# Bucket hash of a fused attention and MLP kernel: planes stationary in narrow column tiles, queries and keys streamed

## The chip, the cores and the metric

The kernel runs on one core of a Trainium2 chip. The metric is the device time in microseconds; lower is better. A profiled execution gives the span of the core's instructions and the trace that is quoted here.

## What is computed

Bucketed (LSH) attention over 2 x 8 heads of 768 tokens with 64 dimensions, then a spatial MLP and a channel MLP. What matters here is the hash of the attention:

```python
q_bits = (np.einsum('bhsd,dk->bhsk', q, proj) > 0)      # 6 planes
k_bits = (np.einsum('bhsd,dk->bhsk', k, proj) > 0)
q_bucket = np.sum(q_bits * powers, axis=-1)             # 0 to 63
k_bucket = np.sum(k_bits * powers, axis=-1)
mask = q_bucket[:, :, :, None] == k_bucket[:, :, None, :]
scores = np.where(mask, scale * q @ k.T, -1e9)
```

followed by a softmax and the product with v. The MLPs are not touched by the change.

## The kernel before

The five engines run programs of their own that meet at semaphores; every order below is written out by hand. The 16 heads are worked in pairs (`NP` = 8), and a pair in `TILES` = 12 steps of 128 queries. Step n (n % 6 is the tile in the head) does this:

- TensorE (`steps`, L551): scores of tile n + 2 (L494, L495, four matmuls of 384 columns), six transposes of the exponentials of tile n (L525) into banks 4 and 5, then the product by V of the three tiles before (L537, L539). Every third step it also turns the product (`turn`, L544) through the bank `MISC`.
- VectorE (`steps`, L980): row maximum of tile n + 2 from PSUM (L948), low halves PTl of the transposed tile (L969), the denominators every third step (L973, L978).
- ScalarE (`steps`, L811): exponentials (L788), high halves PTh (L783), copies and scaling of the product (L794, L802).
- GpSimd (L355): splits the next heads into high and low halves (L357, L360), sums the output halves (L367), and loads and splits weights of the MLPs between. Its program for a head is `split_qk` (high halves of Q, K, Q again, low half of Q, low half of K), a sum, a weight piece, `split_v` (which waits for the product by V of an earlier head), and a sum.
- SP issues the loads of the heads and the round trip of the bucket codes through `code_rows` in DRAM.

The mask is part of the scores: partitions 64 to 127 of `Q2` and `KL` hold one-hot rows of the bucket code, and a match is taken out of a large negative number. They are made by `one_hot` (L938 for queries, L939 for keys) on VectorE at step n % 6 = 2 for the next head. Its first reads are `rows`, the codes spread over 64 partitions by a DMA. `scores` of a head's first tile waits for both (`coded`).

The hash two heads ahead: `hash_planes` (L504) takes the raw queries and keys, queries on partitions 0 to 63 and keys on 64 to 127 of `qk_raw`, as the stationary operand, 128 tokens with a step of six at a time, and streams the 12 columns of `planes`; three tiles at step n % 6 = 1 and three at step 2. The result lies in `MISC` with tokens on partitions. `weigh_bits` (L954) at step 2 compares and weighs it, `sum_bits` (L961) at step 3 sums six bits to a code. Heads 0 to 2 are hashed ahead of the loop (L759 to L769); the codes of heads 0 and 1 are spread by transposes (`spread_buckets`, L514) and copied by ScalarE (L809).

## Time and profile before

| | |
|---|---|
| Time, median of 3 runs | 729.86 us (727.23 to 729.9) |
| Profiled execution | 729.23 us, span 727.0 us |
| TensorE matmul busy | 700.6 us (96%) |
| TensorE weight load busy | 643.0 us (88%) |
| VectorE busy | 361.9 us (50%) |
| ScalarE busy | 302.8 us (42%) |
| GpSimd busy | 313.1 us (43%) |
| Hash matmuls L504 | 192 records, 44.6 us busy |
| Attention stage | about 13 to 290 us of the span |

The page's line of granted clock is at its top figure in all 40 slices. Busy shares are means over stages with different limits: in 120 to 160 us TensorE's matmuls are busy 37.86 of 40 us, VectorE 34.02, ScalarE 31.12 and GpSimd 30.62; behind 300 us VectorE is busy for a third to a half only. So the attention stage has to be read by its order of time. A row of that view gives the start in us, the length in us, engine, line, operation, output and inputs, and in brackets how long the engine sat idle before it and what ended that.

### The profile page before, as it was taken

The numbers are of one execution on the slowest core, as the hardware profiler recorded it, in microseconds if no ns is written. First come the engines' busy times: TensorE is split into PE (matmuls) and PEld (weight loads), VectorE is DVE, ScalarE is ACT, GpSimd is POOL, SyncE is SP. The second block draws the span as 40 slices with busy tenths as digits, with TensorE's granted clock in tenths as the row PEclk, the third lists the DMA queues.
The fourth block names the chain that finished last, engine by engine and source line by source line (L and its number), as shares of the span: only waits on it lengthen the run. The fifth ranks groups of instructions, "written<-read, shape, count | busy, mean of one in ns | idle before, by whom it ended". The sixth has DMA issues, their size and how long they took to land.

```text
span 727.0 us, 11943 instructions
## 1 busy us (share of the span) xinstructions
PE 700.6 (96%) x3864; PEld 643.0 (88%) x3864; DVE 361.9 (50%) x780; ACT 302.8 (42%) x685; POOL 313.1 (43%) x312
## 2 busy tenths in 40 slices
PE   4999999999999999999999999999999999999998
PEld 4998888888888888899989989988799889999996
DVE  3688888888788898353471111113443461111113
ACT  2587777777777789341231111111341241111110
POOL 5867776777555560510004544442300005444441
PEclk9999999999999999999999999999999999999999
DMA  6244444334423200200001112111300001121212
GB/s 209 101 137 128 122 107 143 110 108 116 116 87 87 89 23 1 81 30 1 0 1 59 58 62 79 61 58 58 116 1 0 1 1 60 60 84 58 58 58 87
DMA packets 20650, 51.09 MB, mean 70 GB/s; under 512 B 4496, under 2 KB 6672, under 8 KB 20624
## 3 DMA queue, kind: packets, MB, share of 16 engines
q1 hardware_dynamic: 19280, 45.25, 20.0%
q0 software_dynamic: 1344, 5.51, 2.3%
q8 instruction: 15, 0.25, 0.1%
q14 instruction: 11, 0.09, 0.1%
HBM read 47.56 MB, written 3.19 MB: 70 GB/s over the span
## 4 chain that ended last, share of the span: by engine, by line
PE 79%; DVE 10%; issue 8%; ACT 1%; DVEq 1%; DMA 1%; SPq 0%
PE bank L699 12%; PE bank L725 11%; PE bank L481 7%; PE bank L483 7%; PE bank L482 7%; PE bank L704 6%; PE bank L525 6%; PE bank L729 6%; DVE PTl L969 3%; PE bank L504 3%; PE bank L494 3%; PE bank L495 3%; PE bank L537 2%; PE bank L539 2%; DVE negated L948 2%
## 5 line engine op out<-in xcount | busy, mean ns | idle before, releaser
L357 POOL TENSOR_SCALAR W1h<-w_raw 128x512 fp32r<-128x512 f32 x32 | 19.9, 622 | 279.2 <-PE bank L704 219.9
L1078 DVE SCALAR_TENSOR_TENSOR Hl<-bank,Hh 128x384 fp32r<-128x384 f32 x64 | 35.7, 557 | 208.6 <-ACT Hh L856 208.5
L856 ACT ACTIVATE Hh<-bank 128x384 fp32r<-128x384 f32 x64 | 31.5, 492 | 216.1 <-PE bank L704 216.1
L948 DVE TENSOR_SCALAR_CACHE_REDUCE negated<-bank 128x768 bf16<-128x768 f32 x96 | 91.3, 951 | 44.0 <-PE bank L495 43.0
L783 ACT ACTIVATE PTh<-bank 128x384 fp32r<-128x384 f32 x192 | 86.1, 491 | 49.9 <-PE bank L525 49.4
L969 DVE TENSOR_TENSOR PTl<-bank,PTh 128x384 fp32r<-128x384 f32 x192 | 97.5, 548 | 2.1 <-ACT PTh L783 1.8
L525 PE MATMUL bank<-cst,Pe 128*128 128x128 f32 x576 | 85.3, 282 | 11.6 <-DVE PTl L969 11.6
L525 PEld LDWEIGHTS bank<-cst,Pe 128*128 128x128 f32 x576 | 67.2, 143 | 27.8 <-DVE PTl L969 19.1
L788 ACT ACTIVATE Pe<-bank,neg_max 128x768 f32<-128x768 f32 x96 | 87.1, 907 | 9.9 <-DVE negated L948 9.2
L699 PE MATMUL bank<-XNh,W1l 128*128 128x384 f32 x256 | 86.9, 339 | 0.0
L699 PE MATMUL bank<-XNh,W1h 128*128 128x384 f32 x256 | 86.7, 339 | 0.0
L494 PE MATMUL bank<-KH,Qs 128*128 128x384 f32 x192 | 67.5, 351 | 5.2 <-DVE KL L939 4.4
L725 PE MATMUL bank<-W2l,Hh 128*128 128x512 f32 x180 | 70.9, 394 | 0.0
L725 PE MATMUL bank<-W2h,Hh 128*128 128x512 f32 x180 | 70.8, 393 | 0.0
L537 PE MATMUL bank<-PTh,Vs 128*128 128x384 f32 x186 | 70.4, 379 | 0.0
L495 PE MATMUL bank<-KL,Q 128*128 128x384 f32 x192 | 66.7, 347 | 0.0
L539 PE MATMUL bank<-PTl,Vs 128*128 128x384 f32 x186 | 62.5, 336 | 0.0
L704 PE MATMUL bank<-XNl,W1h 128*128 128x384 f32 x256 | 54.7, 334 | 0.0
L729 PE MATMUL bank<-W2h,Hl 128*128 128x512 f32 x180 | 51.2, 392 | 0.0
L699 PEld LDWEIGHTS bank<-XNh,W1h 128*128 128x128 f32 x256 | 48.1, 188 | 3.5 <-ACT XNh L850 0.7
L699 PEld LDWEIGHTS bank<-XNh,W1l 128*128 128x128 f32 x256 | 48.0, 188 | 2.5
L504 PE MATMUL bank<-planes,qk_raw 128*128 128x12 f32 x192 | 44.6, 358 | 4.8 <-DMA planes<-proj 4.8
(119 smaller groups left out, 1426.8 us busy)
## 6 DMA issues: line engine op xcount, KB each, us to landing
w_raw<-w_ch SPq DMA_DIRECT2D x32, 512.0 KB, 3.5
qk_raw<-qkT SPq DMA_DIRECT2D x16, 384.0 KB, 4.3
q_raw<-qqT SPq DMA_DIRECT2D x16, 384.0 KB, 4.6
k_raw<-kkT SPq DMA_DIRECT2D x16, 384.0 KB, 5.1
v_raw<-v SPq DMA_DIRECT2D x16, 192.0 KB, 4.3
out<-X SPq DMA_DIRECT2D x12, 256.0 KB, 2.1
rows<-code_rows SPq DMA_DIRECT2D x14, 192.0 KB, 4.0
w_raw<-w_spT POOLq DMA_DIRECT2D x6, 384.0 KB, 3.3
```

The costliest lines, as they stand in the source:

```text
L494: nc.tensor.matmul(dst, Qs[s][:, tok], KH[s][:, c * C:(c + 1) * C], start=True, stop=False)
L495: last = nc.tensor.matmul(dst, Q2[s][:, tok], KL[s][:, c * C:(c + 1) * C], start=False, stop=True)
L525: last = nc.tensor.transpose(bank[:, PT_BANK + j, r * P:(r + 1) * P], Pe[n % 2][:, k * P:(k + 1) * P], ident)
L537: nc.tensor.matmul(bank[:, O_BANK, 0:C], Vs[s][:, k, :], PTh[m][:, k, :], start=(k == 0), stop=False)
L699: nc.tensor.matmul(bank[:, h_bank, 0:C], w1[s][:, k * P:(k + 1) * P], XNh[:, k, c * C:(c + 1) * C], start=(k == j == 0), stop=False)
L704: last = nc.tensor.matmul(bank[:, h_bank, 0:C], W1h[s][:, k * P:(k + 1) * P], XNl[:, k, c * C:(c + 1) * C], start=False, stop=(k == KD - 1))
L725: nc.tensor.matmul(bank[:, t, :], Hh[s][:, t * P:(t + 1) * P], w2[s][:, :], start=first and k == 0, stop=False)
L729: last = nc.tensor.matmul(bank[:, t, :], Hl[s][:, t * P:(t + 1) * P], W2h[s][:, :], start=False, stop=False)
L783: nc.scalar.activation(dst, src, ACT.Copy).then_inc(done, 1)
L788: nc.scalar.activation(Pe[n % 2][:, :].rearrange("p (c n) -> p c n", c=2), bank[:, 2 * (n % 2):2 * (n % 2) + 2, 0:C], ACT.Exp, bias=neg_ma ...
L948: nc.vector.tensor_scalar(halves(negated[:, :]), bank[:, 2 * (n % 2):2 * (n % 2) + 2, 0:C], -SCALE, 3.0e38, ALU.mult, ALU.min, accum_out=n ...
L969: nc.vector.tensor_tensor(PTl[m][part], bank[:, PT_BANK + j, 0:C].rearrange("p (k q) -> p k q", k=HC), f32(PTh[m][part]), ALU.subtract).th ...
```

## The change

The operands of the hash change places. `planes` is widened to 32 columns (12 used, the rest zero) and is the stationary operand; the raw queries and keys are streamed as they lie, in four parts of 192 columns, part g into the 32 partitions from 32 g of one bank, so that bits (12 of 32 partitions for each part) lie on partitions and tokens along the row. `make_bits` thresholds them into `bits` (bf16) on VectorE. A matmul with `place` (powers of two at their places, built once at the start) sums the bits to codes: eight rows, query and key codes of four parts (`bucket_codes`); VectorE copies them to `codes`, and the DMA stores them. The whole hash now runs at step 1, the codes' matmul at step 2; `weigh_bits` and `sum_bits` are gone, and the copy stands ahead of the one-hots at step 2. The rows that come back have another order: `one_hot` reads queries and keys contiguously, writes the keys contiguously and the queries with a step of 128 elements.

At the start, head 1's raw data is loaded into `Pe[1]` ahead of head 0's v, its hash follows head 0's directly, and codes of both are spread by matmuls with a broadcast column of `place` ahead of the first scores; VectorE makes head 0's one-hots directly from PSUM. Head 2's hash is at step 2 and its codes at step 3.

```diff
@@ -64,11 +67,12 @@
-        ident16 = put("ident16", [P, P], BF16)
-        planes = put("planes", [P, 2 * NB], F32)
+        planes = put("planes", [P, QUAD], F32)
+        place = put("place", [P, G * 2], BF16)
+        bits = [put(f"bits{s}", [P, W], BF16) for s in range(2)]
+        codes = [put(f"codes{s}", [P, W], BF16) for s in range(2)]
...
-        weighted = put("weighted", [P, 2 * T * NB], F32)
-        cols = put("cols", [P, 2, 2, T], BF16)
+        placed = put("placed", [P, G * 2 * NB], F32)
...
@@ -284,21 +290,20 @@
-            def load_qk(hh, first=False):
-                if not first:
-                    sp.wait_ge(hash_mm, hh)
+            def load_qk(hh):
+                sp.wait_ge(hash_mm, hh)
...
             def spread_row(hh, s, more):
-                sp.wait_ge(buckets, hh + 1)
-                sp.dma_start(code_rows[bass.ds(hh, 1), :].rearrange("a (p n) -> p (a n)", p=P),
-                             cols[:, s, :, :].rearrange("p a t -> p (a t)")).then_inc(row_out, 16)
+                sp.wait_ge(buckets, hh - 1)
+                sp.dma_start(code_rows[bass.ds(hh, 1), :].rearrange("a (p n) -> p (a n)", p=2 * G),
+                             codes[s][0:2 * G, :]).then_inc(row_out, 16)
...
-                sp.wait_ge(coded, 2 * (hh - 1))
+                sp.wait_ge(coded, 2 * hh)
...
             def rows_and_heads(pair, last):
@@ -316,18 +321,19 @@
-            load_qk(0, first=True)
+            sp.dma_start(qk_raw[:, :], qkT[0:1, :, :].rearrange("a r n -> (a r) n")).then_inc(qk_in, 16)
...
+            sp.dma_start(Pe[1][:, :], qkT[1:2, :, :].rearrange("a r n -> (a r) n")).then_inc(qk1_in, 16)
...
-            load_qk(1)
-            load_qk(2)
+            sp.wait_ge(hash_mm, 1)
+            sp.dma_start(qk_raw[:, :], qkT[2:3, :, :].rearrange("a r n -> (a r) n")).then_inc(qk_in, 16)
@@ -495,25 +501,26 @@
-            def hash_planes(hh, tiles):
-                if tiles[0] == 0:
-                    pe.wait_ge(qk_in, 16 * (hh + 1))
-                for t in tiles:
-                    last = nc.tensor.matmul(bank[:, MISC, 2 * t * NB:2 * (t + 1) * NB],
-                                            qk_raw[:, bass.ds(t, P, step=T)], planes[:, :], start=True, stop=True)
-                if tiles[-1] == T - 1:
-                    last.then_inc(hash_mm, 1)
-            def spread_buckets(hh, s):
-                pe.wait_ge(buckets, hh + 1)
-                for a, to in ((1, misc16), (0, o16)):
-                    for t in range(T):
-                        last = nc.tensor.transpose(to[:, t * P:(t + 1) * P],
-                                                   cols[:, s, a, t:t + 1].to_broadcast([P, P]), ident16[:, :])
-                    last.then_inc(kb_mm, 1)
+            def hash_planes(src, to):
+                for g in range(G):
+                    last = nc.tensor.matmul(bank[g * QUAD:(g + 1) * QUAD, to, 0:W], planes[:, :],
+                                            src[:, g * W:(g + 1) * W], start=True, stop=True)
+                last.then_inc(hash_mm, 1)
+            def bucket_codes(hh, s):
+                pe.wait_ge(bits_made, hh + 1)
+                nc.tensor.matmul(bank[0:2 * G, MISC, CODES_AT:CODES_AT + W], place[:, :], bits[s][:, :],
+                                 start=True, stop=True).then_inc(codes_mm, 1)
+            def spread_codes(s, a, at):
+                for g in range(G):
+                    last = nc.tensor.matmul(bank[:, at + g // 2, (g % 2) * W:(g % 2 + 1) * W],
+                                            place[:, 2 * g + a:2 * g + a + 1].to_broadcast([P, P]), bits[s][:, :],
+                                            start=True, stop=True)
+                last.then_inc(kb_mm, 1)
             def transposes(g, n):
@@ -559,19 +566,21 @@
-                        if n == 1:
-                            spread_buckets(1, 1)
-                        if n == 3:
-                            pe.wait_ge(kb_copied, 4)
-                            hash_planes(2, range(T))
-                    elif n % T in (1, 2) and hashed:
-                        if n % T == 1:
-                            pe.wait_ge(o_scaled, START + cc0 + n // HC - 1)
-                        half = n % T - 1
-                        hash_planes(hh0 + n // T + 2, range(HC * half, HC * (half + 1)))
+                        if n == 2:
+                            pe.wait_ge(qk_in, 32)
+                            pe.wait_ge(kb_copied, 2)
+                            hash_planes(qk_raw, MISC)
+                        elif n == 3:
+                            bucket_codes(2, 0)
+                    elif hashed and n % T == 1:
+                        pe.wait_ge(o_scaled, START + cc0 + n // HC - 1)
+                        pe.wait_ge(qk_in, 16 * (hh0 + n // T + 2))
+                        hash_planes(qk_raw, MISC)
+                    elif hashed and n % T == 2:
+                        bucket_codes(hh0 + n // T + 2, (n // T) % 2)
...
-                            pe.wait_ge(bits_weighted, hh0 + n // T + 3)
+                            pe.wait_ge(buckets, hh0 + n // T + 1)
@@ -757,16 +766,22 @@
-            hash_planes(0, range(T))
-            pe.wait_ge(consts_in, 16)
-            pe.wait_ge(ident16_ready, 1)
-            spread_buckets(0, 0)
+            pe.wait_ge(qk_in, 16)
+            hash_planes(qk_raw, MISC)
+            pe.wait_ge(place_ready, 1)
+            pe.wait_ge(bits_made, 1)
+            spread_codes(0, 1, 4)
+            spread_codes(0, 0, 2)
+            pe.wait_ge(qk1_in, 16)
+            hash_planes(Pe[1], O_BANK)
+            pe.wait_ge(bits_made, 2)
+            pe.wait_ge(coded, 1)
+            spread_codes(1, 1, 4)
+            spread_codes(1, 0, 6)
...
-            steps(0, range(1), False, first=True)
-            pe.wait_ge(kb_copied, 2)
-            hash_planes(1, range(T))
-            steps(0, range(1, 4), False, first=True)
+            pe.wait_ge(kb_copied, 1)
+            steps(0, range(4), False, first=True)
@@ -803,10 +818,13 @@
-            def copy_buckets(s):
-                for a, of in ((1, misc16), (0, o16)):
-                    act.wait_ge(kb_mm, 2 * s + 2 - a)
-                    nc.scalar.activation(rows[s][D:P, a * S:(a + 1) * S], of[D:P, 0:S], ACT.Copy).then_inc(kb_copied, 1)
+            def copy_codes():
+                for a, at in ((1, 4), (0, 6)):
+                    act.wait_ge(kb_mm, 4 - a)
+                    nc.scalar.activation(rows[1][D:P, :].rearrange("j (h g a n) -> j a h g n", h=2, g=2, a=2)[:, a],
+                                         bank[D:P, at:at + 2, 0:C].rearrange("j h (g n) -> j h g n", g=2),
+                                         ACT.Copy).then_inc(kb_copied, 1)
             def steps(pair, which, last=False, first=False):
...
@@ -921,23 +937,28 @@
             def one_hot(hh, s, copied=False):
...
-                    dve.wait_ge(kb_copied, 2 * (s + 1))
-                    q = rows[s][D:P, 0:S]
-                    k = rows[s][D:P, S:2 * S].rearrange("j (t p) -> j p t", t=T)
+                    dve.wait_ge(kb_copied, 2)
...
-                    both = rows[s][D:P, :].rearrange("j (p a t) -> j a p t", a=2, t=T)
-                    q = both[:, 0].rearrange("j p t -> j t p")
-                    k = both[:, 1]
+                both = rows[s][D:P, :].rearrange("j (g a n) -> j a g n", g=G, a=2)
+                q = both[:, 0].rearrange("j g (p t) -> j g p t", t=T)
...
-                if not copied:
-                    noh = Q2[s][D:P, :].rearrange("j (t p) -> j t p", t=T)
-                else:
-                    noh = Q2[s][D:P, :]
-                nc.vector.tensor_scalar(noh, q, own[D:P, :], 1.0, ALU.not_equal, ALU.mult).then_inc(coded, 1)
-                nc.vector.tensor_scalar(KL[s][D:P, :].rearrange("j (p t) -> j p t", t=T), k, own[D:P, :], UNMATCHED,
+                nc.vector.tensor_scalar(Q2[s][D:P, :].rearrange("j (t g p) -> j g p t", t=T, g=G), q, own[D:P, :], 1.0,
+                                        ALU.not_equal, ALU.mult).then_inc(coded, 1)
+                nc.vector.tensor_scalar(KL[s][D:P, :].rearrange("j (g n) -> j g n", g=G), both[:, 1], own[D:P, :],
+                                        UNMATCHED, ALU.is_equal, ALU.mult).then_inc(coded, 1)
+            def first_one_hot():
+                dve.wait_ge(own_made, 1)
+                dve.wait_ge(kb_mm, 1)
+                nc.vector.tensor_scalar(halves(KL[0][D:P, :]), bank[D:P, 4:6, 0:C], own[D:P, :], UNMATCHED,
...
+                dve.wait_ge(kb_mm, 2)
+                nc.vector.tensor_scalar(Q2[0][D:P, :].rearrange("j (t h p) -> j h p t", t=T, h=2),
+                                        bank[D:P, 2:4, 0:C].rearrange("j h (p t) -> j h p t", t=T), own[D:P, :], 1.0,
+                                        ALU.not_equal, ALU.mult).then_inc(coded, 1)
             def maximum(g, n, first=False):
@@ -949,17 +970,16 @@
-            def weigh_bits(hh):
+            def make_bits(hh, s, at=MISC):
...
-                nc.vector.scalar_tensor_tensor(out=weighted[:, :], in0=bank[:, MISC, 0:2 * T * NB], scalar=0.0,
-                                               in1=powers, op0=ALU.is_gt, op1=ALU.mult).then_inc(bits_weighted, 1)
-            def sum_bits(hh, s):
-                dve.wait_ge(bits_weighted, hh + 1)
-                with nc.allow_low_precision(reason="bucket numbers are small integers, exact in bfloat16"):
-                    nc.vector.tensor_reduce(cols[:, s, :, :], weighted[:, :].rearrange("p (t a k) -> p a t k", a=2, t=T),
-                                            AX_X, ALU.add).then_inc(buckets, 1)
+                nc.vector.tensor_scalar(bits[s][:, :], bank[:, at, 0:W], 0.0, 1.0, ALU.is_gt, ALU.mult).then_inc(bits_made, 1)
+            def copy_codes(n, s):
+                dve.wait_ge(codes_mm, n)
+                nc.vector.tensor_copy(codes[s][0:2 * G, :],
+                                      bank[0:2 * G, MISC, CODES_AT:CODES_AT + W]).then_inc(buckets, 1)
             def pt_lo(g, n):
@@ -986,20 +1006,21 @@
-                    if hashed and n % T == HC and not first:
-                        dve.wait_ge(row_out, ROW_START + 16 * (hh0 + n // T - 1))
-                        sum_bits(hh0 + n // T + 2, (n // T) % 2)
...
-                    if first and n == 3:
-                        weigh_bits(2)
-                        dve.wait_ge(kb_mm, 4)
-                        sum_bits(2, 0)
+                    if first and n == 2:
+                        make_bits(2, 0)
+                    elif first and n == 3:
+                        copy_codes(1, 0)
+                    elif hashed and n % T == 1:
+                        make_bits(hh0 + n // T + 2, (n // T) % 2)
...
-                        weigh_bits(hh0 + n // T + 2)
+                        dve.wait_ge(row_out, ROW_START + 16 * (hh0 + n // T - 1))
+                        passed(dve)
+                        copy_codes(hh0 + n // T + 1, (n // T) % 2)
...
@@ -1142,19 +1170,14 @@
-            weigh_bits(0)
-            sum_bits(0, 0)
+            make_bits(0, 0)
+            first_one_hot()
...
-            dve.wait_ge(own_made, 1)
-            one_hot(0, 0, copied=True)
+            make_bits(1, 1, O_BANK)
...
-            steps(0, range(1), False, first=True)
-            weigh_bits(1)
-            sum_bits(1, 1)
-            steps(0, range(1, 4), False, first=True)
+            steps(0, range(4), False, first=True)
```

## Rows read from the trace of the kernel before

**Rows 1.** VectorE in order of time, one head with hash (start, length, what)

```profile
100.76 0.96 DVE L948 TENSOR_SCALAR_CACHE_REDUCE negated<-bank 128x768 bf16<-128x768 f32 x1
...
105.16 0.96 DVE L948 TENSOR_SCALAR_CACHE_REDUCE negated<-bank 128x768 bf16<-128x768 f32 x1 [0.45 <-PE bank L495]
...
106.04 0.96 DVE L973 TENSOR_SCALAR den<-sums 128x3 f32<-128x3 f32 x1
...
107.93 0.92 DVE L948 TENSOR_SCALAR_CACHE_REDUCE negated<-bank 128x768 bf16<-128x768 f32 x1
...
110.51 0.96 DVE L948 TENSOR_SCALAR_CACHE_REDUCE negated<-bank 128x768 bf16<-128x768 f32 x1 [0.71 <-PE bank L495]
...
113.91 0.96 DVE L948 TENSOR_SCALAR_CACHE_REDUCE negated<-bank 128x768 bf16<-128x768 f32 x1 [1.50 <-PE bank L495]
...
116.11 0.98 DVE L938 TENSOR_SCALAR Q<-rows,own 64x768 fp32r<-64x768 bf16 x1
...
117.92 0.96 DVE L948 TENSOR_SCALAR_CACHE_REDUCE negated<-bank 128x768 bf16<-128x768 f32 x1
```

**Rows 2.** TensorE in order of time, first half hash and what follows

```profile
110.74 1.40 PE L504 MATMUL bank<-planes,qk_raw 128*128 128x12 f32 x6
111.99 0.42 PE L537 MATMUL bank<-PTh,Vs 128*128 128x384 f32 x1
...
113.49 0.82 PE L525 MATMUL bank<-cst,Pe 128*128 128x128 f32 x6
```

**Rows 3.** VectorE in order of time, head 14, which has no hash

```profile
265.19 0.96 DVE L948 TENSOR_SCALAR_CACHE_REDUCE negated<-bank 128x768 bf16<-128x768 f32 x1 [0.67 <-PE bank L495]
...
267.25 0.96 DVE L948 TENSOR_SCALAR_CACHE_REDUCE negated<-bank 128x768 bf16<-128x768 f32 x1 [0.15 <-PE bank L495]
...
269.33 1.66 DVE L938 TENSOR_SCALAR Q<-rows,own 64x768 fp32r<-64x768 bf16 x1
270.88 0.65 DVE L939 TENSOR_SCALAR KL<-rows,own 64x768 fp32r<-64x768 bf16 x1
271.56 0.96 DVE L948 TENSOR_SCALAR_CACHE_REDUCE negated<-bank 128x768 bf16<-128x768 f32 x1
...
275.77 0.96 DVE L948 TENSOR_SCALAR_CACHE_REDUCE negated<-bank 128x768 bf16<-128x768 f32 x1 [0.39 <-PE bank L495]
...
277.85 0.96 DVE L948 TENSOR_SCALAR_CACHE_REDUCE negated<-bank 128x768 bf16<-128x768 f32 x1
```

**Rows 4.** GpSimd in order of time, both stretches

```profile
102.08 0.59 POOL L367 TENSOR_TENSOR X<-On 128x192 f32<-128x192 f32 x1 [0.48 <-ACT On L802]
...
105.14 1.84 POOL L360 TENSOR_TENSOR Qs<-q_raw,Qs 64x768 fp32r<-64x768 f32 x1
107.06 1.81 POOL L360 TENSOR_TENSOR KL<-k_raw,KH 64x768 fp32r<-64x768 f32 x1
...
269.20 1.00 POOL L360 TENSOR_TENSOR Vs<-v_raw,Vs 128x384 fp32r<-128x384 f32 x1
271.46 0.59 POOL L367 TENSOR_TENSOR X<-On 128x192 f32<-128x192 f32 x1 [1.26 <-ACT On L802]
```

**Rows 5.** All engines in order of time, the start

```profile
9.32 2.55 POOL L360 TENSOR_TENSOR Qs<-q_raw,Qs 64x768 fp32r<-64x768 f32 x1
10.89 1.40 DVE L938 TENSOR_SCALAR Q<-rows,own 64x768 fp32r<-64x768 bf16 x1 [0.69 <-ACT rows L809]
...
13.47 0.66 PE L494 MATMUL bank<-KH,Qs 128*128 128x384 f32 x1 [3.68 <-DVE KL L939]
...
19.89 2.66 PE L504 MATMUL bank<-planes,qk_raw 128*128 128x12 f32 x12
...
25.10 1.49 PE L514 MATMUL bank<-ident,cols 128*128 128x128 bf16 x12
```

**Rows 6.** Groups by line, attention stage (count, busy us, mean ns)

```profile
L961 DVE TENSOR_REDUCE cols<-weighted 128x12 bf16<-128x72 f32 x16 | 3.7, 228 | 0.6
...
L954 DVE SCALAR_TENSOR_TENSOR weighted<-bank,cst 128x72 f32<-128x72 f32 x16 | 3.3, 208 | 3.8 <-PE bank L504 3.8
```

26 lines of the change are left out of this document (18 added, 8 removed).

## The prediction

> **What bounds the kernel now.** I first read the times by stage: in the attention stage (about 13 to 290 us) TensorE and VectorE are both busy almost throughout, so neither share says what an operation is worth. The next view is VectorE's order of time through one head that hashes [rows 1]. I call the start of the row maximum at step n%6 = i **Mi**. M3 (100.76) to the next M3 (117.92) is one head, 17.16 us, and the pattern repeats 13 times (heads 3 to 15 are hashed in it). It splits into M3 to M5 4.40, M5 to M0 2.77, M0 to M1 2.58, M1 to M2 3.40 and M2 to M3 4.01 us. Ahead of M1 and M2 VectorE idles 0.71 and 1.50 us for TensorE's scores: there TensorE is the bound. From M2 to M3 VectorE never idles: maximum, PTl, weighing, two one-hot instructions are the bound. The third thing to see is the denominator at 106.04: three elements take 0.96 us. It waits for GpSimd, as shown below.
>
> TensorE's own order [rows 2] gives the price of the hash: three of the six tiles take 1.25 us (110.74 to 111.99), and this happens at step 1 and at step 2, 2.50 us per head. The eight 384-column matmuls behind take 1.50 us, so 0.19 us for 384 columns.
>
> **What a head without hash looks like.** Head 14 has no hash beside it [rows 3]: M1 to M2 is 2.06, M2 to M3 4.31, M3 to M5 4.21, and M5 to M0 2.08 us. So with 1.34 us of TensorE gone at step 1 the interval shrinks by all of it, but at step 2, where the other half goes, nothing is won: the interval even grows by 0.30 us. The reason is in GpSimd's rows [rows 4]: the low half of V runs 269.20 to 270.20; the query one-hot is issued at 269.33 and takes 1.66 us, that is until 0.79 us after GpSimd is done. The same in the head start [rows 5]: GpSimd's 2.55 us instruction ends at 11.87, the one-hot issued at 10.89 ends at 12.29, 0.42 us later. VectorE waits for GpSimd's long two-input instruction. The Trainium skill, page SBUF — State Buffer, says (SBUF: two separate sides) that VectorE in a two-port mode and GpSimd take one shared port pair exclusively for a whole instruction; the trace agrees with it.
>
> **The change part by part.**
> Step 1, TensorE: leaves 1.34 us (3.40 less 2.06), adds the whole new hash X: four column tiles of 192 columns. The rows show two records for each f32 matmul, so eight matmuls and 1,536 columns, 0.75 us at 0.19 us per 384 if each record streams its columns once, 1.5 us if twice [rows 2]. Side by side in the array they could be as low as 0.35 us; entering and leaving the narrow tiles may add 0.1. I take **X = 1.0**, between the two serial prices with some overlap, with ends 0.35 and 1.6. The page FP8 and Floating Point Precision of the Trainium skill (TensorE Precision Notes) gives true FP32 four passes, and TensorEngine Tiling (Array Packing) (theoretical speedup, key properties) up to 4x for 32-column tiles and a drain at each change of mode; by these alone X would lie anywhere between 0.4 and 1.6, and no row here shows either. M1 to M2 becomes 2.06 + 1.0 = 3.06. VectorE gets a 128x192 thresholding from PSUM there: between the 0.21 us of the 72-element form [rows 6] and the 0.96 of 768 elements [rows 1], by length 0.33 us; it hides in the about 0.15 + X us that VectorE would idle, and costs 0.33 if that cover is gone.
>
> Step 2, TensorE: leaves 1.25 us, adds the codes matmul Y, 192 columns, 0.1 us of streaming, with starts 0.1 to 0.45; I take **Y = 0.25**. This stretch is VectorE's, so none of it is won directly. VectorE: the weighing (0.21) and at step 3 the sum (0.23) go [rows 6], a copy of the codes (0.33, by the same two ends as above) comes. Nothing of this 0.1 us net shows, since both stand ahead of the one-hot, which waits for GpSimd anyway: from head 14, GpSimd's V split follows TensorE's product by V, so its low half ends at M2 + 2.95 + Y = M2 + 3.20 (270.20 less 267.25 is 2.95), while the one-hot is ready at M2 + 2.4 (269.33 less 267.25, and the copy).
>
> The one-hots: keys become contiguous on both sides. The present form adds 0.54 us behind the query's (270.99 to 271.53) [rows 3]; I take the same, with 0.40 as the other end. Queries are now read contiguously and written with a stride of 512 bytes. Nearest rows: after the lock comes free 0.42 us for contiguous on both sides [rows 5], and 0.79 for a read with stride 24 bytes [rows 3, 4]. No row has a strided write; nothing excludes above 1 us. I take **0.7**, nearer to the strided read, since every element again lies apart. M3 = M2 + 3.20 + 0.7 + 0.54 = M2 + 4.44. SBUF — State Buffer (Door 1, on cachelines) says in the Trainium skill that each access to a new 16-byte line pays a penalty; applied to writes it would give the strided price, about M2 + 4.5.
>
> **Where the gain then goes.** GpSimd's next chain begins with the sum of the output halves. In head 14 that starts at 271.46, M2 + 4.21, and follows ScalarE, hence TensorE's turn; Y pushes it to about M2 + 4.36. Call this s. Here it starts nearly together with M3, where in a hashing head it starts 1.32 us behind (102.08 against 100.76). From s its low half of Q starts at s + 3.06 and ends at s + 4.90, the low half of K runs from s + 4.98 to s + 6.79 [rows 4]. The denominator comes at M5 + 0.88 = M3 + 4.21 + 0.88 = M3 + 5.09. With s = M3 - 0.08 it comes 0.19 us after the low half of K has begun and waits for all of it, 1.6 us against 0.96 now. Then M0 = M2 + 4.36 + 6.79 + 0.93 (PTl and reciprocal behind it, 107.00 to 107.93) + 0.03 (as it ended 0.02 behind GpSimd at 106.98) = M2 + 12.11, whatever the one-hots cost in detail. A head is 12.11 + 2.58 + 3.06 = **17.75 us**, 0.59 more than now; 13 times that is +7.7 us.
>
> The start: TensorE leaves two hashes of 2.66 us from between the steps and the 12 spreading transposes of 1.49 us [rows 5]; hash 2 comes back as 1.0 to 1.6. The spread and head 1's hash are moved ahead of the first scores. There the first one-hots read PSUM directly (two of about 0.96 us, as the row maximum does over 768 elements [rows 1], with no copies by ScalarE in between), but the low half of head 0's keys now comes behind them, meets GpSimd's low half of Q, and ends near 12 us; thresholding (0.33) and eight 192-column matmuls (1.3 us, an estimate: in this stretch a 384-column matmul takes 0.66 us in the rows against 0.42 later, though the page's clock line shows full speed) stand between it and the first scores: about 13.8 against 13.47 [rows 5]. So +0.4, then -2.7 (hash 1), -1.4 (spread), about 0 for hash 2, whose step is VectorE's: **-3.6 us**, ends -7 (TensorE's faster rate reached earlier) and 0. Head 14's own one-hots give -0.2. Queues: on SP the row load now waits for one head's more one-hots, at M3; behind it stand the loads of v, q and k, which land (4 to 5 us) long before the splits that read them at the next M2 and M3; nothing. Head 1's raw data goes in ahead of head 0's v, 384 KB: v is late by about 2 us, and its split is not on the way to the scores.
>
> **Sum**: 729.2 (the profiled execution; the median of the runs is 729.9) + 7.7 - 3.6 - 0.2 = **733.1 us**.
>
> **Rivals.**
> (A) The denominator slips in before K's low half. This needs s + 4.98 later than M3 + 5.09, so M3 earlier than M2 + 4.25: both one-hots together below 1.05 us behind the lock. With 0.42 + 0.54 they are 0.96: M3 = M2 + 4.16, the denominator waits at most 0.1 us, M5 to M0 is 2.08 + 0.1 [rows 3], and the head is 4.16 + 4.21 + 2.18 + 2.58 + 3.06 = 16.19, so -12.6 - 3.8 = **712.8 us**. For it: reads are now contiguous, and the keys' form of today, in runs of six elements, adds only 0.54 us for 768 elements, so short runs are not dear. Against: the strided write. The two cases part only 0.2 us ahead of my M3, so it is nearly open: 0.37. With X at 0.6 or 1.6 it gives 707.6 or 720.6.
> (B) The column tiles don't overlap and every tile streams all passes, X = 1.6: step 1 grows to 3.66, as X is longer than the 1.34 that it replaces there, and the head is 18.35 us: **740.9 us**. It decides from X above about 1.35. Chance 0.17, with GpSimd in the way as forecast.
> (C) The tiles overlap well, X = 0.6, with GpSimd still in the way: 17.35 us a head, **727.9 us**, no change. Chance 0.14.
> My forecast is the mechanism that the denominator waits behind K's low half: 0.63, of which 0.32 with X near 1.0 and the rest in B and C, its two wings.
> That the change doesn't do what it says, the tiles not taken as narrow ones, is B's time.
>
> **How the numbers follow.** About half a per cent (3.6 us) is what a measurement of this kernel can tell from no change. Faster: A, nearly whole, and a little of C: 0.39. Slower: B and a bit over half of the forecast: 0.36. Within: 0.25. Range 709 to 741: it takes in A but for its best X, and the forecast up to X = 1.6. The forecast's own range is 727 to 739.
>
> **What would show it.** The new hash's records at step 1: their length from the first to the next product by V is X; above 1.35 step 1 gains nothing. The query one-hot's length and GpSimd's low half of V beside it. The denominator at step 5: 1.6 us long means the forecast, below 0.3 means A, some 0.9 that GpSimd's chain stayed where it is. M3 to M3: 17.8, 16.2 or 18.4. First scores at 13.8. What would make it wrong altogether: a one-hot of much over 1 us, or a V split that no longer meets it.

## The result, and the profile after

The changed kernel takes 725.86 us (median; 724.81 to 726.28), beside 729.22 us (727.23 to 729.94) for the kernel before: a ratio of 0.9959, with an interval of 0.9943 to 0.9974. That is 0.41% faster, 3.4 us, where 733.1 us was forecast. The profiled executions are 726.08 and 729.23 us. First the page of the changed kernel, span and busy times, and below it two groups by line of the attention stage (count, busy us, mean ns, idle before).

```profile
span 723.8 us, 11853 instructions
...
PE 675.3 (93%) x3806; PEld 601.2 (83%) x3806; DVE 378.1 (52%) x779; ACT 301.1 (42%) x683; POOL 306.6 (42%) x312
```

```profile
L947 DVE TENSOR_SCALAR Q<-rows,own 64x768 fp32r<-64x768 bf16 x15 | 24.5, 1631 | 0.5
L993 DVE TENSOR_SCALAR den<-sums 128x3 f32<-128x3 f32 x32 | 22.5, 702 | 0.0
```

TensorE's matmuls are 25 us less busy than before, the weight loads 42 us, and the time is 3 us shorter. VectorE's busy time rose by 16 us. Its two operations for the hash were replaced by two others, the thresholding and the copy of the codes, and these explain only about 4 us of it (0.35 and 0.32 us a head for 0.21 and 0.23). The groups say where most of the rest is. The denominator, three elements, takes 0.70 us on the average, and the query one-hot 1.63 us.

One head that hashes, on VectorE in order of time (start, length, what; in brackets the idle time before and what ended it). It answers to [rows 1]:

```profile
100.16 0.96 DVE L969 TENSOR_SCALAR_CACHE_REDUCE negated<-bank 128x768 bf16<-128x768 f32 x1 [0.45 <-PE bank L501]
...
101.04 1.50 DVE L993 TENSOR_SCALAR den<-sums 128x3 f32<-128x3 f32 x1
...
103.47 0.92 DVE L969 TENSOR_SCALAR_CACHE_REDUCE negated<-bank 128x768 bf16<-128x768 f32 x1
...
106.04 0.96 DVE L969 TENSOR_SCALAR_CACHE_REDUCE negated<-bank 128x768 bf16<-128x768 f32 x1 [0.71 <-PE bank L501]
...
108.75 0.96 DVE L969 TENSOR_SCALAR_CACHE_REDUCE negated<-bank 128x768 bf16<-128x768 f32 x1 [0.55 <-PE bank L501]
...
111.07 1.82 DVE L947 TENSOR_SCALAR Q<-rows,own 64x768 fp32r<-64x768 bf16 x1
112.73 0.57 DVE L949 TENSOR_SCALAR KL<-rows,own 64x768 fp32r<-64x768 bf16 x1
113.33 0.96 DVE L969 TENSOR_SCALAR_CACHE_REDUCE negated<-bank 128x768 bf16<-128x768 f32 x1
```

M5 is 100.16, M0 103.47, M1 106.04, M2 108.75 and M3 113.33. Intervals of the head, before and after (means over the heads that hash):

| | M5 to M0 | M0 to M1 | M1 to M2 | M2 to M3 | M3 to M4 | M4 to M5 | head |
|---|---|---|---|---|---|---|---|
| before | 2.77 | 2.58 | 3.40 | 4.01 | 2.07 | 2.34 | 17.16 |
| after | 3.30 | 2.58 | 2.71 | 4.58 | 1.94 | 2.35 | 17.46 |

M1 to M2 won 0.69 us. M2 to M3 and M5 to M0 gave back 1.10 us, and each of them has a VectorE instruction that is far longer than its work: the query one-hot (1.82) and the denominator (1.50). A head is 0.30 us longer than before. GpSimd in the same stretch answers to [rows 4]:

```profile
98.78 1.84 POOL L366 TENSOR_TENSOR Qs<-q_raw,Qs 64x768 fp32r<-64x768 f32 x1
100.69 1.82 POOL L366 TENSOR_TENSOR KL<-k_raw,KH 64x768 fp32r<-64x768 f32 x1
...
111.03 1.00 POOL L366 TENSOR_TENSOR Vs<-v_raw,Vs 128x384 fp32r<-128x384 f32 x1
113.13 0.62 POOL L373 TENSOR_TENSOR X<-On 128x192 f32<-128x192 f32 x1 [1.09 <-ACT On L817]
```

The denominator is issued at 101.04, inside the low half of K (100.69, 1.82 long, so to 102.51), and ends at 102.54. The one-hot is issued at 111.07, 0.04 us behind the low half of V, which ends at 112.03; it ends 0.86 us later. In an earlier head the order is reversed. VectorE, then GpSimd:

```profile
58.67 1.10 DVE L947 TENSOR_SCALAR Q<-rows,own 64x768 fp32r<-64x768 bf16 x1
59.54 1.35 DVE L949 TENSOR_SCALAR KL<-rows,own 64x768 fp32r<-64x768 bf16 x1
```

```profile
58.77 1.71 POOL L366 TENSOR_TENSOR Vs<-v_raw,Vs 128x384 fp32r<-128x384 f32 x1
```

The query one-hot is issued 0.10 us ahead of the low half of V and takes 1.10 us. Now GpSimd's instruction is the long one, 1.71 us where it is 1.00 above, and the keys' one-hot behind it takes 1.35. So the waiting goes both ways. It is like this in three heads, all of them before 80 us, and M2 to M3 is as long there, 4.55 to 4.57 us. TensorE at steps 1 and 2 answers to [rows 2]:

```profile
106.38 0.53 PE L507 MATMUL bank<-qk_raw,planes 128*32 128x192 f32 x8
106.84 0.44 PE L544 MATMUL bank<-PTh,Vs 128*128 128x384 f32 x1
...
109.08 0.25 PE L514 MATMUL bank<-bits,place 128*8 128x192 bf16 x1
109.26 0.45 PE L544 MATMUL bank<-PTh,Vs 128*128 128x384 f32 x1
```

From the first hash matmul to the next product by V there are 0.46 us, eight records of 192 columns; the codes' matmul takes 0.18 us.

The time difference can be followed by the starts of the 96 row maxima: the first is 0.24 us earlier than before, the seventh 5.7, the twelfth 5.7 (29.47 against 35.13, and 43.47 against 49.17), the last 2.1 (282.45 against 284.56). So the start gives 5.7 us, the heads take back 3.6, and behind the attention stage another 1.0 us is won, in stages that the change does not touch: 5.7 - 3.6 + 1.0 = 3.1.

### The profile page after: what moved, and what is told of

Same layout as the page of the kernel before. It is cut to its first block, busy times and chain, and to the rows that moved or that the text cites. A ratio compares the mean times of both kernels' runs of the same rounds, so it can differ in the third digit from the quotient of the medians.

```text
span 723.8 us, 11853 instructions
## 1 busy us (share of the span) xinstructions
PE 675.3 (93%) x3806; PEld 601.2 (83%) x3806; DVE 378.1 (52%) x779; ACT 301.1 (42%) x683; POOL 306.6 (42%) x312
## 4 chain that ended last, share of the span: by engine, by line
PE 77%; DVE 11%; issue 9%; DVEq 1%; ACT 1%; DMA 0%; SPq 0%
PE bank L708 13%; PE bank L734 12%; PE bank L487 7%; PE bank L489 7%; PE bank L488 7%; PE bank L713 6%; PE bank L532 6%; PE bank L738 6%; DVE negated L969 4%; DVE PTl L989 3%; PE bank L544 3%; PE bank L501 3%; PE bank L500 3%; PE bank L546 2%; DVE KL L949 1%
## 5 line engine op out<-in xcount | busy, mean ns | idle before, releaser
L373 POOL TENSOR_TENSOR X<-On 128x192 f32<-128x192 f32 x32 | 19.5, 608 | 75.5 <-ACT On L817 75.5
L500 PEld LDWEIGHTS bank<-KH,Qs 128*128 128x128 f32 x192 | 37.1, 193 | 17.0 <-DVE KL L949 12.2
```

The lines of the kernel that those rows point to most:

```text
L500: nc.tensor.matmul(dst, Qs[s][:, tok], KH[s][:, c * C:(c + 1) * C], start=True, stop=False)
```

## The experiments: who holds up the head

Theory H: GpSimd's chain sets M0, since the denominator waits for its low half of K. Rival: the denominator's length is cover for TensorE, so nothing is won without it. The first kernel leaves the denominator out: the inverse is taken of the sums themselves, so the addition of 1e-9 is missing. The second is the same edit in the kernel before.

```diff
-                    if n % HC == 2 and c >= 0:
-                        denominator(cc0, c)
...
-                nc.vector.reciprocal(rden[:, c % 2, :], den[:, c % 2, :]).then_inc(rden_done, 1)
+                nc.vector.reciprocal(rden[:, c % 2, :], sums[:, HC * c:HC * (c + 1)]).then_inc(rden_done, 1)
```

> The changed kernel without the addition of 1e-9 to the sums (L993): the reciprocal reads the sums directly, and since every sum is at least 1 the addition changes nothing in f32. Theory 1 (the denominator at step 5 waits for GpSimd's low half of K through a shared port, and VectorE's whole queue stands behind it): M5 to M0 falls from 3.30 to about 2.0, M3 to M3 from 17.46 to about 16.1; over 12 to 13 heads 16 us, so about 710 us. Rival (the wait covers time that something else would take, the turn or the transposes of step 0 would come no earlier because GpSimd's sum or ScalarE holds them): M5 to M0 falls but M0 to M1 and M1 to M2 grow by as much, and the time stays above 720 us.

> The same edit in the kernel before (L973 left out, which changes nothing in f32). Theory 1: its denominator waits 0.9 us less, since it is issued late in the low half of Q: M5 to M0 from 2.77 to about 2.0, so 13 heads give 10 us, about 719 us. With both kernels freed of this wait the change is worth 2.71 + 4.58 against 3.40 + 4.01 in steps 1 and 2, with 0.13 from step 3: 0.25 us a head, 3 us, and 5 to 6 us at the start, so the changed kernel without denominators should be 9 us below this one, against 3.4 between the two as they are. Rival (the denominator is not what separates them): the distance stays at 3 to 4 us.

Measured: 709.1 us with the new hash (ratio 0.9731, 0.9705 to 0.9756) and 718.6 with the old one (0.9855, 0.9825 to 0.9884). M5 to M0 falls to 2.05 to 2.2 us in both. VectorE without the denominator, at step 5, and GpSimd's low half of K beside it:

```profile
95.88 0.96 DVE L969 TENSOR_SCALAR_CACHE_REDUCE negated<-bank 128x768 bf16<-128x768 f32 x1 [0.47 <-PE bank L501]
...
97.70 0.17 DVE L997 RECIPROCAL rden<-sums 128x3 f32<-128x3 f32 x1
98.08 0.96 DVE L969 TENSOR_SCALAR_CACHE_REDUCE negated<-bank 128x768 bf16<-128x768 f32 x1 [0.21 <-issue]
```

```profile
96.39 1.83 POOL L366 TENSOR_TENSOR KL<-k_raw,KH 64x768 fp32r<-64x768 f32 x1
```

From one maximum to the next there are 2.20 us. The reciprocal, also three elements between the same kinds of buffer, takes 0.17 us although it is issued inside the low half of K (96.39 to 98.22): not every small VectorE operation waits there. The distance between the two forms grows from 3.4 to 9.5 us: the gain of the new hash is there, and the denominator's wait held 6 us of it. Theory H stands, the rival falls.

Next, GpSimd's chain moved instead of VectorE's instruction. In its program the sum of an earlier head's output halves now goes ahead of the split of V:

```diff
-                split_v(hh, s)
                 if hh >= 2:
                     sum_halves(hh - 2, 1)
+                split_v(hh, s)
```

> The changed kernel with GpSimd's split of V moved behind the second sum of output halves, nothing else. Theory 2 (the query one-hot of 1.82 us waits for GpSimd's low half of V): the one-hot is then issued with the port free and takes about 1.0, M2 to M3 falls from 4.58 to about 3.9; but the splits of Q and K come 1.6 us later, so that the denominator meets the low half of Q from its start and waits about as long: M3 to M3 17.0, and about 720 us. Rival (the strided write itself costs the 1.8 us): M2 to M3 stays at 4.5 and the time at 726 us or above.

Measured: 703.3 us (ratio 0.9652, 0.9626 to 0.9678), a miss by 17 us to the good side. VectorE, then GpSimd:

```profile
104.67 1.10 DVE L947 TENSOR_SCALAR Q<-rows,own 64x768 fp32r<-64x768 bf16 x1
...
111.34 0.16 DVE L993 TENSOR_SCALAR den<-sums 128x3 f32<-128x3 f32 x1
```

```profile
107.89 1.00 POOL L366 TENSOR_TENSOR Vs<-v_raw,Vs 128x384 fp32r<-128x384 f32 x1
...
111.37 1.83 POOL L366 TENSOR_TENSOR Qs<-q_raw,Qs 64x768 fp32r<-64x768 f32 x1
```

I had expected the one-hot to be relieved and the denominator still to be caught. The one-hot is indeed relieved: it now runs ahead of the low half of V and takes 1.10 us. But the low half of Q has moved too, to 111.37, and the denominator is issued at 111.34: it is 0.03 us ahead and takes 0.16 us. M2 to M3 is 3.84 and M5 to M0 2.05 us. It is the same instruction on the same buffers as the one of 1.50 us above; only its place against GpSimd differs. The margin does not hold everywhere: in two heads of this run the denominator comes 0.3 us behind the low half of Q (63.55 against 63.26 us, and 220.30 against 219.99) and takes 1.56 and 1.53 us, and M5 to M0 is 3.38 and 3.34 us there. The Trainium skill, page SBUF — State Buffer (SBUF: two separate sides), says that VectorE's two-port modes and GpSimd hold a shared port pair for a whole instruction, one against the other; the two lengths, 1.50 and 0.16 us, agree with that.

Both edits together:

> Both edits in the changed kernel: no denominators, V split behind the sum. Theories 1 and 2 together: M2 to M3 3.9, M3 to M5 4.3, M5 to M0 2.0, M0 to M1 2.6, M1 to M2 2.7, so 15.5 us a head against 17.46 now, 12 to 13 heads, 24 us less: about 702 us. If TensorE becomes the bound (it has about 14 us of work a head) or the V split comes too late for the product by V, less: 706 to 712 us.

Measured: 697.6 us (ratio 0.9571, 0.9547 to 0.9596). M2 to M3 is 3.77, M5 to M0 2.05 to 2.17, a head 15.4 us.

Last in this group, who pins M0: the queries' one-hot with the strides turned round. It reads with a step of 12 bytes and writes contiguously.

```diff
-                q = both[:, 0].rearrange("j g (p t) -> j g p t", t=T)
+                q = both[:, 0].rearrange("j g (p t) -> j t g p", t=T)
...
-                nc.vector.tensor_scalar(Q2[s][D:P, :].rearrange("j (t g p) -> j g p t", t=T, g=G), q, own[D:P, :], 1.0,
+                nc.vector.tensor_scalar(Q2[s][D:P, :].rearrange("j (t g p) -> j t g p", t=T, g=G), q, own[D:P, :], 1.0,
```

> The changed kernel with the query one-hot going through the elements in the order of its output: contiguous write, read with a step of six elements (12 bytes), the same result. It still waits for GpSimd's low half of V; what it adds behind that is 0.86 us now. If the strided write is what costs (theory): 0.45 to 0.7 us, M3 0.2 to 0.4 earlier, and since the sum of GpSimd stays where it is the denominator may then slip in ahead of the low half of K, which would give 1.4 us a head more, down to 706 us; if it does not slip in, 726 as now. Rival (read step costs as much as write step, 0.8 us as in the kernel before): M2 to M3 stays at 4.5 and the time at 726 us.

Measured: 724.7 us (ratio 0.9943, 0.992 to 0.9965). VectorE, then GpSimd:

```profile
110.00 1.52 DVE L947 TENSOR_SCALAR Q<-rows,own 64x768 fp32r<-64x768 bf16 x1
111.44 0.61 DVE L949 TENSOR_SCALAR KL<-rows,own 64x768 fp32r<-64x768 bf16 x1
112.08 0.96 DVE L969 TENSOR_SCALAR_CACHE_REDUCE negated<-bank 128x768 bf16<-128x768 f32 x1
...
117.25 1.64 DVE L993 TENSOR_SCALAR den<-sums 128x3 f32<-128x3 f32 x1
...
119.82 0.92 DVE L969 TENSOR_SCALAR_CACHE_REDUCE negated<-bank 128x768 bf16<-128x768 f32 x1
```

```profile
109.97 1.01 POOL L366 TENSOR_TENSOR Vs<-v_raw,Vs 128x384 fp32r<-128x384 f32 x1
```

The low half of V ends at 110.98 and the one-hot 0.54 us later, where the strided write needs 0.86. The keys' one-hot ends 0.53 us behind it instead of 0.41, so M2 to M3 falls by only 0.17 us to 4.41, and M5 to M0 grows by 0.15 to 3.45: the denominator comes earlier and waits longer, 1.64 against 1.50. M2 to M0 is 12.14 against 12.17 us. VectorE's gain is handed over to the wait: GpSimd sets M0, as in the forecast. The time is 1.2 us below the changed kernel's, within what the two intervals leave open.

## The experiments: the price of the column tiles

The same 1,536 columns, on the whole width of the array: `planes` stands in a wider buffer of zeros, four views of it shifted by 32 columns are stationary, and the four products add up in the bank.

```diff
-                    last = nc.tensor.matmul(bank[g * QUAD:(g + 1) * QUAD, to, 0:W], planes[:, :],
-                                            src[:, g * W:(g + 1) * W], start=True, stop=True)
+                    last = nc.tensor.matmul(bank[:, to, 0:W], planes[:, (3 - g) * QUAD:(3 - g) * QUAD + P],
+                                            src[:, g * W:(g + 1) * W], start=(g == 0), stop=(g == G - 1))
```

> The changed kernel with the hash's stationary operand 128 columns wide instead of 32: the planes stand at 32 g to 32 g + 11 of it for part g, zeros elsewhere, and the four parts add up in one bank, so the result is the same and no narrow tiles are used. The price of X without side by side: if the four narrow tiles overlap in the changed kernel (8 records, 0.46 us there), it is now 8 x 192 columns one behind the other, 0.75 us if each record streams once, 1.5 us if twice, M1 to M2 from 2.71 to 3.0 or 3.7, and the time 4 or 12 us above the changed kernel (730 or 738). Rival (the streams are as fast anyway and narrow tiles win nothing): X stays at 0.5 to 0.6 and the time at 726.

Measured: 735.8 us (ratio 1.0088, 1.0064 to 1.0113). TensorE at step 1:

```profile
111.02 1.47 PE L507 MATMUL bank<-qk_raw,planes 128*128 128x192 f32 x8
112.19 0.47 PE L544 MATMUL bank<-PTh,Vs 128*128 128x384 f32 x1
```

Eight records take 1.17 us here and 0.46 us as narrow tiles; M1 to M2 is 3.36 against 2.71 us. By the 0.175 us that 384 columns take in this stage, 192 columns would stream in 0.088 us. A narrow record takes 0.058 us, less than its own stream, so the tiles do overlap; a wide one takes 0.146, more than its stream. Whether the difference is the load of 128 against 32 stationary columns or the passes of f32 is not separated by this run. The Trainium skill, page TensorEngine Tiling (Array Packing) (theoretical speedup), gives up to four times for 32-column tiles; the 2.5 of these two rows lies within it.

## The experiments: the start and the rest

Head 1's hash directly behind head 0's, alone, in the old form (planes streamed, twelve of 12 columns), with the loads in the new order:

```diff
+            pe.wait_ge(qk1_in, 16)
+            hash_planes(1, range(T), Pe[1], PT_BANK + 1)
...
-            steps(0, range(1), False, first=True)
-            pe.wait_ge(kb_copied, 2)
-            hash_planes(1, range(T))
-            steps(0, range(1, 4), False, first=True)
+            steps(0, range(4), False, first=True)
```

> The kernel before with one part of the change alone: head 1's raw data goes to Pe[1] ahead of head 0's v, and its hash, in the old form, directly follows head 0's and its spreading, in bank 5; head 1's codes are made behind head 0's one-hots. Theory 3 (the start's gain of 5.7 us in the changed kernel comes from work taken out from between the first steps, and from TensorE's slow rate ending at 21 instead of 28 us): 2.7 us from the hash less 0.5 for the codes, and if a stretch of hash between the steps is what keeps the rate low, 1.5 to 2.5 us more, so about 725 us. Rival (only the new form of the hash and spread gives it): less than 1 us.

The other half alone: the changed kernel with head 1's hash back behind step 0, its spread back at step 1, and the loads in the old order.

```diff
-            pe.wait_ge(qk1_in, 16)
-            hash_planes(Pe[1], O_BANK)
...
-            steps(0, range(4), False, first=True)
+            steps(0, range(1), False, first=True)
+            pe.wait_ge(qk_in, 32)
+            hash_planes(qk_raw, MISC)
+            steps(0, range(1, 4), False, first=True)
```

> The changed kernel with the order of the start undone: head 1's raw data is loaded behind head 0's hash, hashed in the new form behind step 0 and spread at step 1 (keys and queries one after the other in banks 6 and 7), as in the kernel before; everything else as changed. The heads cost what they cost in the changed kernel, 17.46. Theory 4 (what the changed kernel wins, it wins at the start, and half of that by the new place): the first scores come 0.3 to 1 us earlier, the steps are longer by 0.9 (hash) and 1.6 to 2.5 (spread with copies between), 2 to 3 us net: 728 us, no better than the kernel before. Rival (the new form alone gives the start's gain): 726 us or less.

Measured, each against the runs of the kernel before beside it: 725.8 us for the start alone (ratio 0.9959, 0.9944 to 0.9973) and 727.5 for the hash form alone (0.9989, 0.9968 to 1.001; its ten executions lie between 725.5 and 729.8). The start alone has the whole of the gain that was measured, and by its time the new form alone can't be told from no change.

The traces say what the times do not. The seventh maximum is at 35.13 us before, at 30.08 with the start alone, at 29.10 with the hash form alone and at 29.47 with both. So at the start each half by itself wins what both win together, 5 to 6 us, and there they do not add up. Behind it they differ. The start alone keeps heads of 17.16 us, and its last maximum is at 280.39, 4.2 us ahead of before. The hash form alone pays for its heads of 17.46 us, and its last maximum is at 282.13, 2.4 us ahead.

One thing at the start runs through all kernels. Rows of TensorE in the changed kernel:

```profile
13.68 0.52 PE L501 MATMUL bank<-KL,Q 128*128 128x384 f32 x1
14.00 0.52 PE L500 MATMUL bank<-KH,Qs 128*128 128x384 f32 x1
...
21.65 0.42 PE L500 MATMUL bank<-KH,Qs 128*128 128x384 f32 x1
21.91 0.33 PE L501 MATMUL bank<-KL,Q 128*128 128x384 f32 x1
22.08 0.34 PE L500 MATMUL bank<-KH,Qs 128*128 128x384 f32 x1
```

Until about 21 us a 384-column matmul is 0.52 us long and starts 0.32 us behind the last, 1.2 columns per ns; then it is 0.33 long and starts 0.17 to 0.18 behind the last, 2.2 columns per ns. The profile's row of granted clock (PEclk) is at 9 in all 40 slices and does not show this. The point of the rise differs: 28.62 us before, 21.65 after, 16.95 with the start alone, 15.47 with the hash form alone; in the other kernels with both the old form and the old order 25.7 and 25.8. Did the 2.66 us stretch of 12-column matmuls, gone from between the steps, put it off? To try it, such a stretch is put back into the changed kernel; its result is not used.

```diff
+                        if n == 0:
...
+                            for t in range(T):
+                                nc.tensor.matmul(bank[:, MISC, 2 * t * NB:2 * (t + 1) * NB],
+                                                 k_raw[1][:, bass.ds(t, P, step=T)], planes[:, 0:2 * NB],
+                                                 start=True, stop=True)
```

> The changed kernel with the old form of hash, 12 records of 128 x 12 on head 1's raw keys, put back behind the transposes of step 0 as pure load (its result is not used). Theory 3: the stretch costs its 2.7 us and TensorE's slow rate (384 columns in 0.52 us) goes on beyond 21.2 us, to about 28 as in the kernel before; the first maxima then lie 5 us behind those of the changed kernel. Rival (the rate rises at its own time or by busy time alone): it rises at 21 to 22 us in spite of the stretch, and only 2.7 us are lost.

And the changed kernel once more, letter for letter:

> The changed kernel once more, unedited, for its time against the same runs of the kernel before and for the start: theory 6 (when TensorE's slow rate ends differs from execution to execution of the same instructions): the first 384-column matmul of 0.42 to 0.44 us lies somewhere between 13 and 24 us, not at 21.65 again, and the first maxima shift by 1 to 3 us with it; the time 725 to 726.5 us. Rival (the rate ends by what the kernel does): 21.6 us again.

TensorE with the stretch, then the repeated kernel, then the padded kernel of the next experiment:

```profile
19.77 2.65 PE L573 MATMUL bank<-planes,k_raw 128*128 128x12 f32 x12
22.27 0.42 PE L500 MATMUL bank<-KH,Qs 128*128 128x384 f32 x1
```

```profile
17.13 0.42 PE L500 MATMUL bank<-KH,Qs 128*128 128x384 f32 x1 [0.89 <-ACT Pe L803]
```

```profile
30.05 2.74 PE L505 MATMUL bank<-planes,qk_raw 128*128 128x12 f32 x12
...
33.10 0.52 PE L540 MATMUL bank<-PTl,Vs 128*128 128x384 f32 x1
```

With the stretch the rate rises directly behind it, at 22.27 us, much as without it. The time is 729.2 us (a single execution), and the last maximum is 3.2 us later: 2.65 for the stretch itself and 0.6 more. The repeated kernel took 725.5 us (ratio 0.9963, 0.9949 to 0.9976), and its rise is at 17.13 us, where the first execution had 21.65, with the same instructions. So this stretch does not hold the rise back, and the point is not set by the instructions alone; that three kernels with old form and order had it latest is left unexplained. Nor is the rate always up for good. In the padded kernel it rises at 25.77 us and falls back to 0.32 us a matmul from 32.6 to 35.3 us, behind a stretch of 12-column records. The kernel before without denominators does the same, behind the same stretch (32.6 to 34.9 us). The kernel before has this stretch too, at 30.56 us, and stays fast behind it. The wide run falls back from 30.4 to 32.8 us with no such stretch ahead, but behind idle times of 1.60 and 0.61 us. What brings the rate down is open. The point of the rise isn't worth much where it could be read alone: 4.5 us earlier, between the two executions of the changed kernel, brought the seventh maximum forward by 0.6 and the last by 0.5 us.

Last the 1.0 us behind the attention stage. There nothing of the work changed, but the buffers did: the new small ones take 1,216 bytes a partition more than the removed ones, so the large ones behind them lie elsewhere. The kernel before with 1,216 unused bytes for each partition:

```diff
+        put("pad", [P, 304], F32)
         own = put("own", [P, 1], F32)
```

> The kernel before with 1,216 bytes a partition left free behind its small tiles, so that all large tiles lie where the changed kernel has them; no other edit. Theory 5 (the 1.0 us that the changed kernel wins in the two spatial stages, which it does not touch, comes from where the tiles lie): the gates of a spatial stage come every 3.12 us instead of 3.18, and the time is 1 us below the kernel before, 728. Rival (something else in the changed kernel): 3.18 and no difference.

VectorE in the spatial MLP, the kernel before and below it the padded one:

```profile
342.00 0.56 DVE L1108 TENSOR_TENSOR gsum<-bank,b_row 128x384 f32<-128x384 f32 x1 [1.69 <-PE bank L483]
...
345.18 0.56 DVE L1108 TENSOR_TENSOR gsum<-bank,b_row 128x384 f32<-128x384 f32 x1 [1.69 <-PE bank L483]
```

```profile
342.43 0.56 DVE L1109 TENSOR_TENSOR gsum<-bank,b_row 128x384 f32<-128x384 f32 x1 [1.63 <-PE bank L484]
...
345.55 0.56 DVE L1109 TENSOR_TENSOR gsum<-bank,b_row 128x384 f32<-128x384 f32 x1 [1.63 <-PE bank L484]
```

Measured: 727.5 us (ratio 0.9984, 0.9971 to 0.9996). Two gates follow each other by 3.18 us before and 3.12 with the pad, the 3.12 of the changed kernel; the 384-column matmuls between them start 0.1767 and 0.1733 us apart. With 16 gates this is 1.0 us. The other traces agree: every kernel derived from the changed one has 3.12 us, and the three with the old addresses have 3.18. The addresses alone do it; why is open.

Finally the version that takes it all: no denominator, V split behind the sum, queries read with the step.

> The changed kernel with three edits together: no denominators (the reciprocal reads the sums), V split behind the second sum, and the query one-hot written contiguously and read with a step of six. The two waits for GpSimd are gone, so VectorE alone bounds M2 to M3 (3.77 in the run with the first two edits), and the one-hot is 1.10 us there. If the contiguous write saves in the open what it saved behind the wait (0.86 to 0.54), M2 to M3 falls to about 3.45 and 13 heads give 4 us: 693.5 us. Rival (as with the denominator, the gain is taken by something of GpSimd's or TensorE's next in line): M2 to M3 falls but another interval grows, and the time stays at 697 us.

```profile
114.00 0.96 DVE L969 TENSOR_SCALAR_CACHE_REDUCE negated<-bank 128x768 bf16<-128x768 f32 x1 [0.57 <-PE bank L501]
...
116.25 0.77 DVE L947 TENSOR_SCALAR Q<-rows,own 64x768 fp32r<-64x768 bf16 x1
```

Measured: 694.8 us (694.55 to 694.91; ratio 0.953, 0.9512 to 0.9548), 31 us ahead of the changed kernel. The one-hot takes 0.77 us, where it is 1.10 with the strided write (the run with both edits), and M2 to M3 is 3.58 instead of 3.77, not the 3.45 expected. From 116.25 us to M3 no long instruction of GpSimd runs beside the one-hots.

## Why the prediction was wrong, point by point

**The head: right in its mechanism.** The forecast said that the one-hot waits for the low half of V, that the sum starts at M2 + 4.36, that the denominator is caught by the low half of K for 1.6 us, and that M0 = M2 + 12.11. Measured: the sum at 113.13, M2 + 4.38; the denominator 1.50 us; M2 to M0 12.17 us. The runs without the denominator and with the sum moved show it as cause, not only as order of rows. That the numbers lie so close is in part luck: the forecast moved the start of the sum by 0.15 us, to M2 + 4.36, where its own Y of 0.25 gives M2 + 4.46; Y was measured at 0.18, which gives 4.39. M2 to M3 was 4.58, not 4.44: the low half of V ended at M2 + 3.28 instead of 3.20, the strided write 0.86 us behind it instead of 0.7, and the keys 0.41 us behind that instead of 0.54. As forecast, this did not matter for M0.

**X, the step that failed.** The term "I take X = 1.0" was mis-sized: M1 to M2 is 2.71, less 2.06 is 0.65, and the eight records take 0.46. The head was forecast at 17.75, is 17.40 with X = 0.65, and was measured at 17.46 us. That is 0.29 us a head, 3.8 over 13: where the forecast has +7.7 and -0.2 for head 14, the maxima show +3.6. This is rival C, given 0.14 and 727.9 us. The ends 0.35 and 1.6 held X; the value between them leaned on serial streaming, for which no row spoke. Rival B fell with the changed kernel's own rows. The wide run shows what lay behind it: without overlap the eight records cost 1.17 us and the kernel loses 0.9%.

**The start: mis-sized too.** -3.6 us was forecast (its terms, +0.4, -2.7 and -1.4, add up to -3.7), within -7 and 0; -5.7 was measured. The first scores are at 13.21, not 13.8. All engines in order of time:

```profile
8.98 1.81 POOL L366 TENSOR_TENSOR Qs<-q_raw,Qs 64x768 fp32r<-64x768 f32 x1
9.72 1.88 DVE L1176 TENSOR_TENSOR KL<-k_raw,KH 64x768 fp32r<-64x768 f32 x1
...
9.81 0.87 PE L507 MATMUL bank<-Pe,planes 128*32 128x192 f32 x8 [2.09 <-DMA Pe<-qkT]
...
12.05 1.46 PE L520 MATMUL bank<-bits,place 128*128 128x192 bf16 x8 [1.37 <-DVE bits L976]
...
13.21 0.67 PE L500 MATMUL bank<-KH,Qs 128*128 128x384 f32 x1
```

The low half of head 0's keys (L1176) waits for GpSimd's low half of Q (8.98, to 10.79) as forecast, but ends at 11.60 and not near 12; head 1's hash lies beside it. From there to the first scores are 1.61 us, thresholding and spread, as costed (0.33 and 1.3). The 0.6 us are small beside the rest, which lies between the steps: from the first maximum to the seventh are 14.59 us against 20.01 before. Part of that is the rate, up at 21.65 instead of 28.62 us, part the stretches of 2.66 and 1.49 us that went; the two are not separated. The run with the hash form alone adds that the move of head 1's hash, for which the forecast took its -2.7, is not needed for a gain of this size.

**The term that was missing.** The -1.0 us behind the attention stage, from the addresses of the buffers, had no place in the sum.

Together: from +3.9 forecast to -3.15 measured, by the two profiled executions, are 7.0 us: the heads 3.9, the start 2.1, the addresses 1.0. All three errors had the same sign, and the forecast lay only about 0.5% from no change, so the sign turned. Rival A, the denominator ahead of the low half of K, did not happen in the changed kernel. The moved sum reached a state of this kind, with the denominator ahead of the low half of Q: 703.3 us, by a margin of 0.03 us, and not in every head. The range, 709 to 741 us, held the time, but it was wide enough for any of the rivals.

## What to carry to other kernels

When two engines share a port, read the small instructions too: a three-element VectorE operation that is 1.5 us long is waiting. Taking it off the path was worth 17 us here, moving GpSimd's chain against it 23 us, and both together 28 us, against 3.4 for the whole change. A gain on TensorE is only worth what the other engines' chain lets through, so write out which chain sets the end of the loop before sizing the gain. And where ends of an unknown price are a factor of more than four apart and the verdict depends on it, keep the sign of the forecast as open as the price is.

## What was not expected of the hardware

Four 32-column tiles of f32 matmuls cost 0.058 us for each record of 192 columns, less than one stream of 192 columns at the rate of the 384-column ones (0.088 us); the expected drain at the change of tile size is within the 0.65 us by which the interval grew. A VectorE operation on 64x768 elements that had waited for GpSimd ended 0.86 us behind it when it wrote with a step of 512 bytes, and 0.54 us behind it when it read with a step of 12 bytes and wrote contiguously; without a wait the two took 1.10 and 0.77 us. A waiting pair could be seen from both sides: the denominator took 1.50 us instead of 0.16, and in other heads GpSimd's low half of V took 1.71 instead of 1.00. TensorE's early half rate, 1.2 columns per ns, which the clock row does not show, first ended anywhere from 13.81 (the wide run) to 28.62 us, and in three runs it came back once for some 2.5 us between 30 and 36 us. And 1,216 bytes of padding changed the pitch of unrelated matmuls by 2%.
